# Recurrence in steps of four head pairs by half a batch, with full-width level matmuls and first-layer blocks of 384 and 512 tokens

### What is the reference?

```python
B, H, S, D = 4, 8, 768, 48
for t in range(S):
    kt, vt, rt, wt = k[:, :, t], v[:, :, t], r[:, :, t], w[:, :, t]
    cur = einsum('bhd,bhe->bhde', u[None] * kt, vt)
    y[:, :, t] = einsum('bhd,bhde->bhe', rt, state + cur)
    state = wt[:, :, :, None] * state + einsum('bhd,bhe->bhde', kt, vt)
x = y.transpose(0, 2, 1, 3).reshape(B * S, H * D)          # 3072 x 384
h = x @ w_in                                               # 384 -> 2048
x = (h * clip(h + 3.0, 0.0, 6.0) / 6.0) @ w_out            # 2048 -> 384
out = ((x @ w_a) * (x @ w_b)) @ w_out2                     # 384 -> 1536 twice, 1536 -> 384
```

### What was edited?

A step now takes all four pairs of a batch over half of its 768 positions: each of the two streams x of a step holds two pairs by 384 positions. States pass from the first half to the second through `carry`. A half batch (384 tokens) is whole after one step, and mixing begins in the second step instead of the third. So that block 0 needs only the first half batch, the first dense block is cut into blocks of 384, 512, 512, 512, 384, 384, 384 tokens (7 x 16 tiles instead of 6 x 16). The diagonal and the first level share one set of matmuls (`first`): odd queries, and even queries scaled by u, against even keys and odd keys scaled by u. The other levels stream all 64 queries of a chunk instead of the 32 that the level uses. Heads use 48 rows and columns instead of 64. The constants have semaphores of their own, so that the first matmuls do not wait for the identity matrix; the loads of dense weights wait for the slots of the first steps.

```diff
@@ sizes @@
+
+
+FIRST, TOP, TURN, UPDATE, OUTPUT = 0, NL - 1, NL, NL + 1, NL + 2
+NSLOT = NL + 3
 NTAKEN = NSLOT - 2
-NSTEP = B * NPAIR // 2
+SEG = S // 2
+NCS = SEG // C
+NSTEP = 2 * B
 NPLACE = 8
+SUMS = (2 * NCS, 2 * NCS - 2)
 
 DM = H * D
 KT = DM // P
 TOK = B * S
 TB = 512
-NBLK = TOK // TB
+
+BLOCKS1 = (384, 512, 512, 512, 384, 384, 384)
+BLOCKS2 = (512,) * 6
+BLOCKS = BLOCKS1 + BLOCKS2
+STARTS = tuple(sum(BLOCKS1[:t]) for t in range(len(BLOCKS1))) + tuple(sum(BLOCKS2[:t]) for t in range(len(BLOCKS2)))
+NB1, NB2 = len(BLOCKS1), len(BLOCKS2)
 F1, F2 = 2048, 1536
 NF1, NF2 = F1 // P, F2 // P
-N1 = NBLK * NF1
-NALL = N1 + NBLK * NF2
+N1 = NB1 * NF1
+NALL = N1 + NB2 * NF2
 WS1 = 2 * DM
 WS2 = 3 * DM
 NLATE = 2
 
-NMIX = NPLACE * (NSTEP - 2)
...
@@ sync: loads of the dense weights @@
-            for n in range(4):
-                load_slice(n)
-            for x in range(2):
-                load_v(0, x)
-            for n in range(4, NF1):
-                load_slice(n)
+            for n in range(NF1):
+                sp.wait_ge(s_slot[1], 2 + n // 2 if n < 14 else 8)
+                load_slice(n)
...
@@ tensor @@
-            def level(s, x, slot):
-                p = 2 * s + x
-                rk = rkw[p % 4]
-                if slot != DIAG:
-                    pe.wait_ge(s_taken[x], NTAKEN * s + slot)
-                elif s:
-                    pe.wait_ge(s_yev, 2 * (s - 1) + x + 1)
-                if slot == DIAG:
-                    pe.wait_ge(s_ru[x], s + 1)
-                elif slot > 1:
-                    pe.wait_ge(s_up[x], NL * s + slot - 1)
+            def first(s, x):
+
+                r_at, k_at, e_at = place_of(s, x), decay_at(x), EVEN_R + x
+                pe.wait_ge(s_bonus[x], 3 * (s + 1))
+                if s:
+                    pe.wait_ge(s_yev, 4 * (s - 1) + 2 * (x + 1))
                 for c in range(NT):
                     for h in range(2):
-                        r = slice(HP * h, HP * (h + 1))
                         for g in range(2):
                             at = c * P + g * C
-                            if slot == DIAG:
-                                queries, n = decay[x][r, at:at + C], C
-                            else:
-                                L = LEVELS[slot - 1]
-                                queries, n = side(rk, HP * h, at + L, L, HALF // L, L, 1, HP), HALF
-                            last = nc.tensor.matmul(att_ps[x][g * C:(g + 1) * C, h, c * n:(c + 1) * n],
-                                                    rk[r, S + at:S + at + C], queries, start=True, stop=True)
+                            queries = AP(rkwd, HP * h * WID + r_at + at + 1, [[WID, D], [e_at - r_at - 1, 2], [2, HALF]])
+                            last = nc.tensor.matmul(att_ps[x][half(g), h, c * C:(c + 1) * C],
+                                                    cols(head(h), k_at + at, C), queries, start=True, stop=True)
                 last.then_inc(s_slot[x], 1)
 
+            def level(s, x, slot):
+                r_at = place_of(s, x)
+                pe.wait_ge(s_taken[x], NTAKEN * s + slot)
+                pe.wait_ge(s_up[x], NL * s + slot)
+                for c in range(NT):
+                    for h in range(2):
+                        for g in range(2):
+                            at = r_at + c * P + g * C
+                            queries, n = cols(head(h), at, C), C
+                            last = nc.tensor.matmul(att_ps[x][half(g), h, c * n:(c + 1) * n],
+                                                    cols(head(h), S + at, C), queries, start=True, stop=True)
+                last.then_inc(s_slot[x], 1)
...
-                for n in (2, 1, 4, 3, 6, 5, 8, 7, 10, 9, 11):
+                pe.wait_ge(s_local, 2 * s + x + 1)
+                for m in (2, 1, 4, 3, 8, 5, 10, 7, 0, 9, 6, 11):
+                    a, n = divmod(m, NCS)
+                    if n == 0 and s % 2 == 0:
+                        continue
                     for h in range(2):
-                        r = slice(HP * h, HP * (h + 1))
-                        last = nc.tensor.matmul(att_ps[x][r, n % 2, n // 2 * C:(n // 2 + 1) * C],
-                                                rkv[r, S + n * HP:S + (n + 1) * HP], rkv[r, n * C:(n + 1) * C],
+                        state = carry[x][head(h), a, :] if n == 0 else cols(head(h), r_at + S + m * D, D)
+                        last = nc.tensor.matmul(att_ps[x][head(h), m % 2, m // 2 * C:(m // 2 + 1) * C],
+                                                state, cols(head(h), r_at + m * C, C),
                                                 start=False, stop=True, skip_group_check=True)
                 last.then_inc(s_slot[x], 1)
...
                         for p, (wp, xp) in enumerate(PASSES):
                             last = nc.tensor.matmul(
-                                h_ps[i][:, 0:TB], weights(second, f, wp, half * DM + k * P), XS[x_buffer(t)][:, xp, k, :],
+                                h_ps[i][:, 0:w], weights(second, f, wp, half * DM + k * P), XS[x_buffer(t)][:, xp, k, 0:w],
                                 start=(p == 0 and k == 0), stop=(p == 2 and k == KT - 1))
...
-            pe.wait_ge(s_const, 48)
             for s, i, n in places():
-                if s < NSTEP and i < 7:
-                    for x in range(2):
-                        if i < 6:
-                            level(s, x, (DIAG, 2, 3, 4, 5, 6)[i])
-                        else:
+                if s < NSTEP:
+                    if i == 0:
+                        for x in range(2):
+                            first(s, x)
+                    elif i < 6:
+                        for x in range(2):
+                            level(s, x, i)
+                    elif i == 6:
+                        for x in range(2):
                             updates(s, x)
-                elif s < NSTEP:
-                    outputs(s, 0)
+                    else:
+                        outputs(s, 0)
                 if n is not None:
                     hidden(n)
                 if s < NSTEP:
-                    if i == 0:
-                        for x in range(2):
-                            level(s, x, 1)
...
@@ vector @@
         def _(dve):
+            def take_first(s, x):
+                dve.wait_ge(s_slot[x], NSLOT * s + FIRST + 1)
+                nc.vector.copy_predicated(
+                    AP(A[x], 1, [[2 * NT * C, P], [NT * C, 2], [C, NT], [-1, 2], [2, HALF]]),
+                    AP(first_mask, 0, [[C, P], [0, 2], [0, NT], [HALF, 2], [1, HALF]]),
+                    AP(att_ps[x], 0, [[1024, P], [512, 2], [C, NT], [HALF, 2], [1, HALF]])).then_inc(s_taken[x], 1)
+
             def take_scores(s, x, slot):
+                L = LEVELS[slot]
                 dve.wait_ge(s_slot[x], NSLOT * s + slot + 1)
-                if slot == DIAG:
-                    out = A[x][:]
-                    mk = AP(on_diag, 0, [[C, P], [0, 2], [0, NT], [1, C]])
-                    dt = att_ps[x][:, :, 0:NT * C].rearrange("p h (c t) -> p h c t", c=NT)
-                else:
-                    L = LEVELS[slot - 1]
-                    out = AP(A[x], L, [[2 * NT * C, P], [NT * C, 2], [C, NT], [2 * L, HALF // L], [1, L]])
-                    mk = AP(mask, (slot - 1) * HALF, [[(NL - 1) * HALF, P], [0, 2], [0, NT], [L, HALF // L], [1, L]])
-                    dt = AP(att_ps[x], 0, [[1024, P], [512, 2], [HALF, NT], [L, HALF // L], [1, L]])
+                out = AP(A[x], L, [[2 * NT * C, P], [NT * C, 2], [C, NT], [2 * L, HALF // L], [1, L]])
+                mk = AP(mask, (slot - 1) * HALF, [[(NL - 2) * HALF, P], [0, 2], [0, NT], [L, HALF // L], [1, L]])
+                dt = AP(att_ps[x], L, [[1024, P], [512, 2], [C, NT], [2 * L, HALF // L], [1, L]])
+                dve.wait_ge(s_mask, 16)
                 nc.vector.copy_predicated(out, mk, dt).then_inc(s_taken[x], 1)
...
+                done = sums_before(s)
+                for n in range(1, NCS + 1 - s % 2):
+                    for a in range(2):
+                        m = a * NCS + n
+                        new = carry[x][:, a, :] if n == NCS else cols(slice(0, P), k_at + m * D, D)
+                        u = att_ps[x][:, (m - 1) % 2, (m - 1) // 2 * D:((m - 1) // 2 + 1) * D]
+                        if n == 1 and s % 2 == 0:
+                            nc.vector.tensor_copy(new, u).then_inc(s_sum[x], 1)
+                        else:
+                            old = carry[x][:, a, :] if n == 1 else cols(slice(0, P), k_at + (m - 1) * D, D)
+                            dve.wait_ge(s_sum[x], done - 1 if n > 1 else sums_before(s))
+                            nc.vector.scalar_tensor_tensor(new, old, cols(slice(0, P), chunk_at + m - 1, 1), u,
+                                                           op0=ALU.mult, op1=ALU.add).then_inc(s_sum[x], 1)
+                        done += 1
...
@@ scalar @@
+            def bonus(s, x):
+
```

(101 more changed lines are left out.)

262 lines of the change are left out of this document (124 added, 138 removed).

### What did one profiled run look like?

The page is one execution under the profiler, slowest core; times in us unless marked ns, Lnnn a source line. Parts: engine busy times, 40 slices in busy tenths (PEclk is TensorE's granted clock), DMA queues, the critical chain, the costliest instruction groups (busy, mean ns, idle before and its releaser), DMA issues.

```text
span 1091.3 us, 26487 instructions
## 1 busy us (share of the span) xinstructions
PE 1038.2 (95%) x12056; PEld 851.0 (78%) x12056; DVE 462.2 (42%) x742; ACT 331.6 (30%) x517; POOL 111.8 (10%) x129
## 2 busy tenths in 40 slices
PE   4767999999999999999999999999999999999998
PEld 4666778787877787788888888888888888888886
DVE  5476866675657574343333322222222222222221
ACT  1213433333243323433334442122222212222222
POOL 2055430202020200100000330000000000000000
PEclk8657999999999999999999999999999999999999
DMA  9423030213021011000001210000000000000000
GB/s 316 161 84 111 22 117 4 94 38 103 19 69 63 3 32 37 21 1 1 1 1 62 92 63 1 1 29 1 1 29 1 29 1 1 29 1 1 29 1 29
DMA packets 14991, 46.28 MB, mean 42 GB/s; under 512 B 2336, under 2 KB 2464, under 8 KB 14880
## 3 DMA queue, kind: packets, MB, share of 16 engines
q1 hardware_dynamic: 14880, 44.59, 11.9%
HBM read 38.68 MB, written 4.72 MB: 40 GB/s over the span
## 4 chain that ended last, share of the span: by engine, by line
PE 90%; DVE 4%; issue 3%; ACT 1%; DMA 1%; SPq 1%; ACTq 0%
PE h_ps L396 46%; PE acc_ps L411 31%; PE att_ps L318 7%; PE att_ps L367 2%; DVE rkw L477 2%; PE att_ps L359 1%; PE att_ps L331 1%; DVE A L462 1%; PE att_ps L345 1%; DMA ident<-ident_in 1%; SPq L211 1%; DVE rkw L490 1%; DMA X<-Y 0%; DVE XS L498 0%; ACT act L623 0%
## 5 line engine op out<-in xcount | busy, mean ns | idle before, releaser
L396 PE MATMUL h_ps<-XS,W_rest 128*128 128x512 f32 x1080 | 258.3, 392 | 0.0
L396 PEld LDWEIGHTS h_ps<-XS,W_rest 128*128 128x128 f32 x1080 | 202.8, 188 | 45.7
L396 PE MATMUL h_ps<-XS,W 128*128 128x512 f32 x864 | 221.6, 401 | 4.5 <-ACT XS L611 2.3
L411 PE MATMUL acc_ps<-G,W 128*128 128x512 f32 x864 | 217.5, 396 | 1.3 <-ACT X L642 1.3
L513 DVE TENSOR_TENSOR G<-act,G 128x512 fp32r<-128x512 f32 x168 | 117.1, 697 | 190.6 <-ACT G L635 190.6
L396 PEld LDWEIGHTS h_ps<-XS,W 128*128 128x128 f32 x864 | 159.7, 189 | 40.9 <-ACT XS L611 2.7
L411 PEld LDWEIGHTS acc_ps<-G,W 128*128 128x128 f32 x864 | 160.8, 188 | 38.8 <-ACT G L635 1.7
L508 DVE TENSOR_TENSOR act<-act,h_ps 128x512 f32<-128x512 f32 x72 | 49.5, 688 | 290.0 <-ACT act L625 290.0
L635 ACT ACTIVATE G<-act 128x512 fp32r<-128x512 f32 x168 | 106.1, 632 | 199.5 <-PE acc_ps L411 132.5
L411 PE MATMUL acc_ps<-G,W_rest 128*128 128x512 f32 x540 | 134.1, 393 | 0.8 <-DVE G L513 0.8
L625 ACT ACTIVATE act<-h_ps 128x512 f32<-128x512 f32 x72 | 43.0, 597 | 285.0 <-PE h_ps L396 285.0
(11 more groups left out here) (38 smaller groups left out, 486.4 us busy)
## 6 DMA issues: line engine op xcount, KB each, us to landing
rkw<-rkw_in SPq DMA_DIRECT2D x16, 768.0 KB, 6.1
rkw<-rkw_in SPq DMA_DIRECT2D x16, 384.0 KB, 6.6
W_raw<-w_in SPq DMA_DIRECT2D x16, 384.0 KB, 9.2
rkw<-v_in SPq DMA_DIRECT2D x16, 384.0 KB, 4.5
W_rest_raw<-w_in SPq DMA_DIRECT2D x10, 576.0 KB, 3.7
out<-X SPq DMA_DIRECT2D x18, 256.0 KB, 2.2
X<-Y SPq DMA_DIRECT2D x24, 48.0 KB, 2.1
W_first_raw<-w_in SPq DMA_DIRECT2D x2, 576.0 KB, 4.1
```

What stands on the lines that cost most here:

```text
L396: last = nc.tensor.matmul(h_ps[i][:, 0:TB], weights(second, f, wp, half * DM + k * P), XS[x_buffer(t)][:, xp, k, :], start=(p == 0 and k = ...
L411: last = nc.tensor.matmul(acc_ps[:, k, 0:TB], weights(second, f, wp, at + k * P), G[buffer(n)][:, gp, :], start=(f == 0 and p == 0), stop= ...
```

### How long did it take before?

| | |
|---|---|
| time, median of 3 (range) | 1096.53 us (1093.18 to 1098.6) |
| profiled execution: time, span | 1093.05 us, 1091.3 us |
| TensorE matmul / weight load busy | 1038.2 us / 851.0 us |
| VectorE, ScalarE, GpSimd busy | 462.2, 331.6, 111.8 us |
| granted clock, 12 to 62 us and 62 to 112 us | 0.66, 0.66 |
| granted clock, 112 to 1000 us | 1.00 |
| TensorE's share of the chain that ended last | 90% |

### What did the forecast say?

Lone steps were taken as bound by their chain of waits, mixed steps by TensorE. Savings of 21 + 17 + 3 - 3 + 1 - 9 = 30 us gave 1067 us, range 1052 to 1088.

### What happened to the run time?

New time over old: 0.9714, so faster.

The changed kernel takes 1064.18 us (median, 1063.82 to 1064.97) for 1095.32 us of the kernel before: ratio 0.9714, 95% interval 0.9687 to 0.9741, so about 31 us or 2.9% faster. The profiled execution has a span of 1062.6 us for 1091.3.

The account below looks back on a forecast made before the run.

Parts of the forecast that it names:

- The merge: Diagonal and first level share one group: 17 us from seven mixed steps (1.6 TensorE, 0.9 waiting), 2.8 in the lone step.
- A lone step less: Tiles start after one step: a 42.2 us step without tiles disappears, its 20.7 us TensorE work moves under tiles; 21 saved.
- Narrow matmuls: First-layer tiles of 384 columns: 1,152 matmuls in place of 864, put at 180 ns each, costing 9 us.
- Narrow tiles held by VectorE: Two steps of the recurrence with narrow tiles may be held by VectorE: minus 3 us.
- The rival: Narrow matmuls no longer hide 188 ns weight loads: at 230 ns each, 66 us more, near 1124 us; slower 0.07.
- Wide queries for nothing: Level matmuls: wider queries cost almost nothing, 96 matmuls taking 1.63 us with 64 columns, 1.60 with 32.
- start: Beginning of the recurrence: starting without the identity matrix gives 1 to 2 us; 1 entered the sum.

### Why was the prediction right?

The forecast was 1067 us, 30 us less than before; the time is 1064.2, 31 us less. The direction and the main mechanism hold. That the sum comes so close is in part luck, because errors of several terms cancel.

**The main cause.** The largest part of the gain is that tiles of the dense block enter the recurrence one step earlier. Before, two steps ran without tiles, 42 us each, with TensorE waiting on and off; now there is one such lone step, and the TensorE work of the other lies under tiles. With tiles entering one step later again, and the blocks cut into 512 tokens as before, the kernel takes 1080.0 us: 15.8 of the 31 us (11 to 20 by the intervals). The merge of diagonal and first level is worth 8 (1072.4 us with two sets of matmuls in place of one). The weight loads that wait for the steps are worth 0 to some 4 (1066.5 us with the loads free; the intervals overlap). With the three undone together the kernel takes 1093.2 us, the time before the change (ratio 0.9987, 0.9968 to 1.0005).

**A lone step less, 21 us: right in kind, the size only roughly.** The prediction took a lone step of 42.2 us less its 20.7 us of TensorE work. The measured 15.8 is not that term alone. Undoing the early start also undoes what came with it: 1.7 us lost by narrow matmuls, up to 8 by narrow tiles held by VectorE, and 3.6 us gained, because TensorE stood for 2.3 and 1.3 us where the last step and a block ended together, and now a block runs on across that point. By these terms 21 would leave 15. The kernel with the late start has a wait of its own on top, though: the first block's split into high and low parts falls beside GpSimd's subtractions and takes VectorE 6.63 us for 2.13, and TensorE waits 6.9 us for it. So some 4 us of this account are open, and its closeness to 15.8 is no proof of the single terms.

**Narrow matmuls, 9 us lost at 180 ns each: too much.** 1,152 matmuls of 384 columns take 174 ns each where nothing disturbs them, 1.5 ns over three quarters of 230, or 1.7 us in all. The rival, that a narrow matmul no longer hides a weight load on record with 188 ns, is refuted: loads are on record in all of 100 us, 574 of them with 188 ns each in the mean, and still one begins every 174 ns, so the records overlap. The Trainium skill, TensorE: Matmul & The Clock Gate, section LDWEIGHTS, gives a load as its columns over 1.2 in ns, which is an estimate of 107 ns for 128; by that the load never bound, and the trace agrees that it did not at 174 ns.

**Narrow tiles held by VectorE, 3 us lost: the engine right, the size and the reason wrong.** GpSimd's subtractions for the low halves of the weights cost the changed kernel 8 us: without them it takes 1056.2. The change moves them. Before, GpSimd spends 12.9 us on them in the second lone step and 20 us in the first step with tiles, which are wide; after, 16 us in each of the two steps with narrow tiles, which have the least slack. While GpSimd subtracts, VectorE's raising of a level, its multiplication of queries and keys by decays, takes up to 2.3 us for 0.95. Without the subtractions the second of these steps falls from 50.5 to 45.1 us. The first falls only from 52.4 to 50.3: a low granted clock at its start (0.50 from 52 to 60 us) holds it without them too. The Trainium skill, SBUF — State Buffer, section Who interferes with whom, says that a VectorE instruction with two inputs in SBUF contends with a GpSimd instruction that reads SBUF; the trace agrees: the multiplication has both inputs in SBUF and doubles, the copy that reads PSUM and a mask, between two of them, keeps its 0.58 us. The prediction read only the mean of that line before the change (1,061 ns), in which the few slow ones are hidden. How much of the 8 us was paid before too, no run shows. The raisings of the first step with tiles are as slow there (17.57 us for 12), yet that step lasts 56.9 us, within 2 us of the later ones.

**The merge, 20 us gained: the step that failed.** The prediction priced it as a group of TensorE (1.6 us) and a wait (0.9 us) in each of seven mixed steps and 2.8 us in the lone one. It is 8 us. The price is right in the two mixed steps of 512-token tiles in which no block begins: 2.4 and 2.1 us. Where a block begins, VectorE has two merged copies of 1.9 us, two raisings and the split of the block in a row before the tile, and in the sixth step TensorE stands 1.7 us until the split is done: in the three such steps the merge is worth 2 us together, at most 4. In the two steps with narrow tiles, which VectorE holds, it is worth 1.2 and 0.2. In the lone step it is worth nothing. There the group does cost time when it is put back, 2.3 us up to the last level (34.17 for 31.83 us). But then the outputs ran at the fast pace, 0.89 us for 48 matmuls in place of 1.53, and the step ended when it does in the changed kernel; why the pace differs is open. A cheaper group on an engine counts only where this engine bounds the step.

**Wide queries for nothing: right.** With 32 queries again the kernel takes 1063.2 us, within its interval of the changed kernel's.

**Not in the sum.** The recurrence starts 3.0 us earlier (1 was put in), and the lone step is 38.3 us long for 42.2. No single part explains the shorter lone step: with the late start, two sets of matmuls or free loads alone it lasts 38.0 to 39.5 us, with the three together 42.7 and 41.2. The trace before has 13.7 us of waits put down to issue in the matmuls of the recurrence, nearly all in its two lone steps, the trace after 4.5 and with the loads free 6.5; that the order of the weight loads causes them is not shown. The failed and the missing terms nearly cancel: 30 + 7 (narrow matmuls) - 5 (VectorE, if all 8 us came with the change) - 12 (merge) + 3.6 (end of the recurrence) + 2 (start) + 0 to 4 (loads) = 26 to 30, for 31 measured.

### What carries over to other kernels?

Work that hides under a bound engine is worth what that engine has left; starting the overlap one stage earlier paid about 16 of 31 us here, the largest single part, though the change trimmed each step too. Price a saved group of instructions step by step: in steps that another engine bounds, or that wait for a block's preparation on another engine, it is worth little (here 0 to 1.3 us where 2.5 were forecast). When an overlap begins earlier, see what background work (here GpSimd's subtractions) moves into the stretch with the least slack, and look at single instructions there, not at the mean of the line.

### What did the runs show of the hardware?

A raising (a multiplication of 128x768 elements) on VectorE takes 0.95 us alone and 1.8 to 2.3 us while GpSimd subtracts; a predicated copy from PSUM between them does not change (0.58 and 0.56 us). The split of a block, three two-input instructions of 512 columns, takes 2.13 us alone and 6.63 beside the subtractions. A predicated copy of 768 elements takes 1.0 us with plain patterns and 1.9 us where each of its halves goes to every second element, so the merged copy costs what the diagonal's (1.0 us) and the first level's of 384 elements (1.0 us) cost together.

Groups of 96 matmuls on 64x64 quarters cost 1.60 us with 32 streamed columns and 1.63 with 64: a pair of load and matmul every 17 ns with either.

The granted clock did not tell all in the lone step. The windows view of the changed kernel shows 1.00 there, the full 2.4 GHz:

```profile
8.00:46.00 38.00, 29.82 (x934) 27.51 (x936) 23.10 (x46) 10.40 (x19) 10.42 (x14) 1.00 0.73 268
```

Yet in its timeline the same group takes 2.89 us in that stretch and 1.63 us later:

```profile
21.93 2.89 PE L354 MATMUL att_ps<-rkwd 48*64 48x64 f32 x96 [0.30 <-DVE rkwd L514]
...
74.06 1.63 PE L354 MATMUL att_ps<-rkwd 48*64 48x64 f32 x96
```

In the kernel before the windows view has 0.50, 1.2 GHz, from 70 to 80 us, and there a group takes 2.84 us:

```profile
70.00:80.00 10.00, 8.43 (x293) 8.12 (x294) 9.00 (x12) 0.00 (x0) 1.34 (x1) 0.50 0.01 3
```

```profile
75.43 2.84 PE L318 MATMUL att_ps<-rkw 64*64 64x32 f32 x96 [0.29 <-DVE rkw L477]
```

So the lone step ran at the slow pace in both kernels, though the column shows the full clock in one of them: the duration of a known group is the surer reading.
